# Denominators in another PSUM bank, interleaved output tiles and earlier preparation in an attention and two-layer-MLP kernel

## What was changed

There are three edits; nothing that is computed changes.

1. `sums_ds` puts the nine columns of sums for pairs 4 and up in the bank `sd`, behind the downsampled scores and the local denominators. `pe_scores_loc` no longer waits for `s_normd`; `pe_scores_ds`, one slot later, does.
2. In the last batch, PE takes the first three of four f steps of output tiles 0 and 1, then the fourth step of each, then tiles 2 and 3. The code for output tiles is now the function `pe_first_out`, and tile 1 has the waits of tile 0 too.
3. `act_last_batch` and `dve_last_batch` have the same work in other places: nearly all of it earlier, and unit 2's high part, which ACT made in group 0 of pass 1's first chunk, is now made at the end of the last batch, ahead of that chunk.

```diff
-            return sc[:, LOC + DT * k:LOC + DT * (k + 1)]
+            first = DT * DS + 6 * TJ + DT * k
+            return sd[:, first:first + DT]
...
-            if i > PAIRS:
-                pe.wait_ge(s_normd, i)
             for t in range(2):
                 nc.tensor.matmul(sc[:, 512 * t:512 * t + LOC], ident16[:, :],
...
                 pe.wait_ge(s_subd, i)
                 pe.wait_ge(s_norml, i)
+            if i > PAIRS:
+                pe.wait_ge(s_normd, i)
...
+                for m in range(2):
+                    pe_first_out(pe, BATCH - 1, cp, m, 0, NF[0] - 1)
+                for m in range(2):
+                    pe_first_out(pe, BATCH - 1, cp, m, NF[0] - 1, NF[0])
+                for m in range(2, MT):
+                    pe_first_out(pe, BATCH - 1, cp, m, 0, NF[0])
...
                 for i in SPLIT_NEXT[ps].get(j, []):
-                    act_unit_hi(a, ps, i)
+
+                    if (ps, i) != (1, 2):
+                        act_unit_hi(a, ps, i)
...
             if cp == 1 and j == 4:
-                act_operand_hi(a, 0, 7)
-            if cp == 1 and j == 5:
-                act_operand_hi(a, 0, 3)
-            if cp == 1 and j == 6:
                 act_unit_hi(a, 1, 1)
+            if cp == 1 and j == 7:
+                act_unit_hi(a, 1, 2)
```

More of the change, by code:

```diff
@@ L948, in pe_mlp, with pe_first_out @@
             else:
[L949 to L964, removed]
+                pe_first_out(pe, it, cp, j - NF[0], part * NF[0] // 2, (part + 1) * NF[0] // 2)
+        def pe_first_out(pe, it, cp, m, f0, f1):
+            c = 2 * it + cp
+            pos = 2 * NF[0] + m
+            if f0 == 0:
+                if c == 0:
+                    pe.wait_ge(s_firstlo[NF[0] + m], 1)
+                wait_bank(pe, it, cp, pos)
+            _, _, a, _ = UNITS[0][NF[0] + m]
+            for f in range(f0, f1):
+                if m < 2 and f < NF[0] - 1:
+                    pe.wait_ge(s_hlo, hlo_count(c, f))
+                elif m < 2:
+                    pe.wait_ge(s_hlast, c + 1)
+                last = split_products(mlp_bank(it, pos), a + f * P, (h_hi[:, f, :], h_lo[:, f, :]),
+                                      f == 0, f == NF[0] - 1)
+            if f1 == NF[0]:
+                last.then_inc(s_out, 1)
         BANK_2, BANK_4 = bank(4, HALF), bank(7, HALF)
@@ L1083, in _ @@
             for cp in range(2):
-                for j in range(NF[0] + MT):
+                for j in range(NF[0]):
                     for part in range(2):
                         pe_mlp(pe, BATCH - 1, cp, j, part)
+                for m in range(2):
[4 more added lines that the diff above has]
+                    pe_first_out(pe, BATCH - 1, cp, m, 0, NF[0])
             for g in range(len(CHUNK_LIST)):
@@ L1356, in act_last_batch @@
         def act_last_batch(a, cp, j):
-            if cp == 0 and j == 4:
+            if cp == 0 and j == 3:
                 act_unit_hi(a, 1, 0)
-            if cp == 1 and j == 1:
+            if cp == 0 and j == 6:
                 act_operand_hi(a, 0, 2)
                 act_operand_hi(a, 0, 1)
-            if cp == 1 and j == 2:
                 act_operand_hi(a, 0, 5)
-            if cp == 1 and j == 3:
+            if cp == 0 and j == 7:
                 act_operand_hi(a, 0, 4)
                 act_operand_hi(a, 0, 6)
+            if cp == 1 and j == 0:
+                act_operand_hi(a, 0, 7)
+            if cp == 1 and j == 1:
+                act_operand_hi(a, 0, 3)
             if cp == 1 and j == 4:
-                act_operand_hi(a, 0, 7)
-            if cp == 1 and j == 5:
-                act_operand_hi(a, 0, 3)
-            if cp == 1 and j == 6:
                 act_unit_hi(a, 1, 1)
+            if cp == 1 and j == 7:
+                act_unit_hi(a, 1, 2)
         @block.scalar
@@ L1683, in dve_last_batch @@
         def dve_last_batch(d, cp, j):
+            if cp == 0 and j == 4:
+                dve_unit_lo(d, 1, 0)
             if cp == 0 and j == 5:
-                dve_unit_lo(d, 1, 0)
-            if cp == 1 and j == 0:
                 dve_operand_sum(d, 0, 5)
-            if cp == 1 and j == 1:
                 dve_operand_sum(d, 0, 6)
-            if cp == 1 and j == 2:
+            if cp == 0 and j == 6:
                 dve_operand_sum(d, 0, 4)
                 dve_operand_sum(d, 0, 7)
-            if cp == 1 and j == 3:
+            if cp == 0 and j == 7:
                 dve_operand_lo(d, 0, 2)
-            if cp == 1 and j == 4:
[L1697 to L1702, removed]
+                dve_operand_lo(d, 0, 1)
+            if cp == 1 and j == 0:
+                dve_operand_lo(d, 0, 5)
+            if cp == 1 and j == 1:
+                dve_operand_lo(d, 0, 4)
+            if cp == 1 and j == 2:
+                dve_operand_lo(d, 0, 6)
+            if cp == 1 and j == 4:
                 dve_operand_lo(d, 0, 7)
                 dve_operand_lo(d, 0, 3)
-            if cp == 1 and j == 7:
+            if cp == 1 and j == 5:
                 dve_unit_lo(d, 1, 1)
```

## The computation

```python
# attention: batch 4, heads 8, sequence 576, head size 64
q_d, k_d, v_d = means of q, k, v over 4 neighbouring positions      # 144 positions
out_d  = softmax(scale * q_d @ k_d.T) @ v_d                         # downsampled branch
scores = where(|i - j| < 4, scale * q @ k.T, -1e9)
out    = repeat(out_d, 4) + softmax(scores) @ v                     # local branch
x = out.reshape(2304, 512)
x = (silu(x @ w_gate) * (x @ w_val)) @ w_out      # w_gate, w_val 512 x 1536, w_out 1536 x 512
y = (relu(x @ w_in) ** 2) @ w_out2                # w_in 512 x 2048, w_out2 2048 x 512
```

## Where the time went without the edit

| | us |
|---|---|
| median of 3 runs | 983.1 |
| lowest, highest | 976.0, 985.01 |
| the profiled execution's own time | 981.25 |
| its span, first to last instruction | 979.5 |
| mean granted TensorE clock, share of full | 0.975 |
| PE busy | 923.8 (94% of the span) |
| DVE busy | 650.8 (66%) |
| ACT busy | 403.1 (41%) |
| POOL busy | 229.5 (23%) |

### Its profile

The page is one execution under the profiler, slowest core; times in us unless marked ns, Lnnn a source line. Parts: engine busy times, 40 slices in busy tenths (PEclk is TensorE's granted clock), DMA queues, the critical chain, the costliest instruction groups (busy, mean ns, idle before and its releaser), DMA issues.

```text
span 979.5 us, 17127 instructions
## 1 busy us (share of the span) xinstructions
PE 923.8 (94%) x6704; PEld 887.5 (91%) x6704; DVE 650.8 (66%) x1110; ACT 403.1 (41%) x733; POOL 229.5 (23%) x279
## 2 busy tenths in 40 slices
PE   5897898898999899999999999999999999999998
PEld 4586887787899899999999999999999999999998
DVE  6646355355436774778776679958597857687775
ACT  2544345335424544354644354524253433434331
POOL 5664434435225210032200031300141100112000
PEclk8779999999999999999999999999999999999999
DMA  6652223222124111133121132001123111212412
GB/s 191 191 153 80 75 87 89 75 87 64 47 77 127 37 42 34 32 97 97 33 98 33 65 98 97 1 1 33 31 84 100 46 33 33 76 33 76 129 66 65
DMA packets 70880, 71.36 MB, mean 73 GB/s; under 512 B 27280, under 2 KB 58000, under 8 KB 70800
## 3 DMA queue, kind: packets, MB, share of 16 engines
q1 hardware_dynamic: 68496, 65.55, 22.3%
q10 hardware_dynamic: 2304, 4.72, 1.3%
HBM read 56.10 MB, written 14.16 MB: 72 GB/s over the span
## 4 chain that ended last, share of the span: by engine, by line
PE 75%; DVE 13%; ACT 6%; issue 3%; SPq 2%; DMA 1%; ACTq 0%; DVEq 0%
PE mlp_ps L928 10%; PE mlp_ps L929 10%; PE mlp_ps L930 10%; PE sc L928 5%; PE sc L929 5%; PE sc L930 5%; PE xp L928 4%; PE xp L929 4%; PE xp L930 4%; PE sc L770 2%; PE sd L928 2%; PE sd L929 2%; PE sd L930 2%; PE tr L928 2%; DVE w_lo L1516 2%
## 5 line engine op out<-in xcount | busy, mean ns | idle before, releaser
L1297 ACT ACTIVATE wh_hi<-hbuf 128x384 fp32r<-128x384 f32 x144 | 72.3, 524 | 85.7 <-DVE hbuf L1580 61.1
L689 POOL TENSOR_TENSOR w_raw<-w_raw 128x256 f32<-128x256 f32 x16 | 19.7, 1230 | 354.4 <-DMA w_raw<-w_in 354.4
L1588 DVE TENSOR_TENSOR wh_lo<-hbuf,wh_hi 128x384 fp32r<-128x384 f32 x144 | 76.5, 563 | 24.2 <-ACT wh_hi L1297 20.6
L1543 DVE TENSOR_TENSOR ring<-ring_raw,ring 128x768 fp32r<-128x768 f32 x96 | 91.6, 977 | 0.0
L1246 ACT ACTIVATE ring<-ring_raw 128x768 fp32r<-128x768 f32 x96 | 75.1, 836 | 26.2 <-DVE ring_raw L1537 25.9
L928 PE MATMUL mlp_ps<-ring,w_hi 128*128 128x384 f32 x240 | 80.6, 336 | 1.9 <-DVE vbuf L1556 1.3
L930 PE MATMUL mlp_ps<-ring,w_lo 128*128 128x384 f32 x240 | 80.2, 334 | 0.0
L929 PE MATMUL mlp_ps<-ring,w_hi 128*128 128x384 f32 x240 | 80.2, 334 | 0.0
L928 PE MATMUL mlp_ps<-wh_hi,w_hi 128*128 128x384 f32 x216 | 73.2, 339 | 3.3 <-DVE wh_lo L1588 2.2
L930 PE MATMUL sc<-wh_hi,w_lo 128*128 128x384 f32 x216 | 72.2, 334 | 0.0
L930 PE MATMUL mlp_ps<-wh_hi,w_lo 128*128 128x384 f32 x216 | 72.2, 334 | 0.0
(11 more groups left out here) (201 smaller groups left out, 2725.3 us busy)
## 6 DMA issues: line engine op xcount, KB each, us to landing
ring_raw<-x_whole SPq DMA_DIRECT2D x24, 384.0 KB, 3.6
ring_raw<-y_whole SPq DMA_DIRECT2D x24, 384.0 KB, 3.7
qk_sb<-qT SPq DMA_DIRECT2D x16, 288.0 KB, 3.0
qk_sb<-kT SPq DMA_DIRECT2D x16, 288.0 KB, 3.3
v_grp<-v SPq DMA_DIRECT2D x32, 144.0 KB
x_whole<-x_f ACTq DMA_DIRECT2D x16, 288.0 KB, 2.6
y_whole<-ypart SPq DMA_DIRECT2D x3, 1536.0 KB, 6.2
v_win<-v SPq DMA_DIRECT2D x64, 64.0 KB, 2.7
```

What stands on the lines that cost most here:

```text
L689: nc.gpsimd.tensor_tensor(block(5), block(7), block(4), ALU.add).then_inc(s_usum[i], 1)
L1297: nc.scalar.activation(hi[:, f, t, :], hbuf[:, e, :], ACT.Copy).then_inc(s_shhi, 1)
L1543: nc.vector.tensor_tensor(ring[:, SLOTS[g][p], 1, :, :], whole(g, p), ring[:, SLOTS[g][p], 0, :, :].bitcast(F32), ALU.subtract).then_inc(s ...
L1588: nc.vector.tensor_tensor(lo[:, f, t, :], hbuf[:, e, :], hi[:, f, t, :].bitcast(F32), ALU.subtract)\
```

## Forecast, written ahead of the run

PE bounds the kernel, busy 923.8 of 979.5 us, so only its waits and low clock give time. Slots 29.5 (22.0 waits, 7.5 clock) plus 3.8 at the end make 33.3 from 981.25: 948 us, range 942 to 959.

## Measured

Change in run time: -3.9%.

The changed kernel takes 943.84 us (median of 4 runs, 942.87 to 945.5) against 983.29 us (median of 4, 976.0 to 985.01): ratio 0.9614, 95% interval 0.9564 to 0.9665. The gain is 39 us between the medians; a gain of about 35 was forecast (948.0 against 983), with 942 to 959 us as the range. The two profiled executions, 981.25 and 945.5 us, differ by 35.75.

A forecast was written before the change was run, and what follows sets the result against it.

The forecast's parts named there:

- falls of the clock that stay: Rival, slots: the clock falls although the waits go; 955.5 us, chance 0.16.
- an end that gives nothing: Rival, pass 1's start: unit 2's sums or load hold ACT, or chunk 7's `h_lo` is late; 952 us, chance 0.08.
- a wait that only moves: Rival, slots: PE waits instead at the `probs_d` transposes or downsampled scores; 977.5 us, chance 0.05.
- waits in the slots: Attention slots: PE's waits for the normalisation before local scores, 23.0 us, go except 1.0; 22.0 us gained.
- falls of the clock: Attention slots: five falls of PE's clock behind those waits, 1.5 us each, vanish; 7.5 us gained.
- passage into pass 1: Last batch to pass 1: group 1's product 2 starts 3.8 us earlier, all of edit 2 included.
- The new wait in the first slot: First slot `j` = 4: PE waits 1.0 us for `h_lo` in place of 4.7.
- The wait for the bank of tile 3: Chunk 7's fourth product, last batch: a new PE wait of 0.25 us, given also as 0.2 to 0.3.
- The one at product 6: Group 0 of pass 1: a new PE wait of 0.9 us, released by ACT's copy of product 1.
- the row's price: Unit 2's four POOL sums: 1.45 us each beside busy DVE, 5.8 us, against 8.1 by the lockout rule.
- the same time for the median: Whole kernel: 948 us, summed from the profiled execution, kept for the median, though that execution lies 1.9 below its median.
- The rival "slower": Slots: PE with fewer pauses is granted 1.2 GHz for long; 948 + 85 = 1033 us if throughout, chance 0.03.

The follow-up runs named there:

- fillers: Kernel before, with 8 or 18 extra unused matmuls on PE ahead of the waiting local scores of pairs 5 to 15: 973.92 us, ratio 0.9933.
- the second profile: The changed kernel profiled again, nothing altered: 658.16 us from product 2 of group 1 to the end, against 658.06 before.
- edit 2 alone: Kernel before with only the first output tiles of the last batch interleaved: 981.19 us, ratio 1.0.
- edit 3 alone: Kernel before with only pass 1's first operands and units prepared in other places: 980.28 us, ratio 0.9985.
- the low parts: Changed kernel with both small repairs, DVE making low parts of output weights 5 and 6 in slots 2 and 4 instead of 3: 943.38 us.

## Afterwards

### Why the prediction was right, and where its terms were off

The mechanism held: the edits add up as forecast, the rivals (falls of the clock that stay, an end that gives nothing, a wait that only moves, a lower clock under denser work) are each refuted by the profile after: 1.00 in the slots, 4.3 us in the passage, no wait at `probs_d` in the slots. By terms, in us:

| term of the sum | forecast | measured | from |
|---|---|---|---|
| waits in the slots | 22.0 | 22.5 | fillers against the changed kernel |
| falls of the clock | 7.5 | 8.4 | before against fillers |
| passage into pass 1 | 3.8 | 4.3 | windows |
| behind it | 0 | 0.65 | windows; chance (658.16 in the second profile) |
| what the median gains beyond the profiled execution | 1.85 | 3.7 | 983.1 - 981.25; 39.45 - 35.75 |

- *Waits.* I added up the idle column (2.83, 1.39). Between starts the same waits are 2.93 and 1.47 us, since the modelled end of the matmul in front hides part of the gap. The new wait in the first slot was 0.9, forecast 1.0. DVE's room before the `probs_d` transposes was 0.5, forecast 0.7, which cost nothing here.
- *Clock.* 1.6 a fall instead of 1.5, and 0.4 us for restarts behind the waits that had no fall. That five falls of this size were there is the profile's count and not a constant: in another profile one fall cost 2.8 (19.13 - 16.35).
- *Passage.* The wait for the bank of tile 3 was 0.3, as forecast. The one at product 6 was 0.4 instead of 0.9: POOL's four sums took 5.25 us, not 5.8, because the first started at 277.58, just ahead of DVE's first low part (277.64), and took 0.74; so ACT was through 0.7 us earlier. Here the row's price stood against the rule's, 5.8 us against 8.1, and the row was nearer: the largest sum was 1.72 where the estimate by the rule was 2.0 for each. By that rule (the Trainium skill, SBUF — State Buffer, "Who interferes with whom") the two engines lock each other out for whole instructions. The trace agrees that both slow down, POOL from 0.74 to between 1.34 and 1.72 and DVE's low part of an operand from 0.95 to about 1.45. Why the sums took less than the estimate was not tried; DVE's pauses between operations were not in it.
- *Median.* The largest miss. I kept the same time for the median, with a profiled execution 2.0 us below it before (981.25 against 983.29); after, the profiled one was the slowest of four, 1.7 above. One account is that the median of before carries more falls than its profiled execution, so that edit 1 had more to take away. This is not shown: three profiles with the old waits (before, edit 2 alone, edit 3 alone) have five falls each, and slots of 187.51, 187.52 and 188.91 us. The other is chance in four runs: the start of the slots moves by 5.6 us between profiles, in kernels with and without the change. Which it is stays open.
- *The rival "slower".* Its price was reckoned wrong. If a stretch takes twice its time at 1.2 GHz, 170 us of slots would cost about 170 more and not 85. It did not come, and the forecast does not rest on it.

What I said would show it did: no idle before L758, no clock under 1.00 from 60 to 240 us, 31.0 us for eight slots (31.4 forecast), no wait for `h_lo` in the last batch, none in the slots at `probs_d`. The wait before product 6 came too, less than half as long as forecast.

### What to carry to other kernels

A short wait on PE can cost more than its length: look at the granted clock right behind it, and count the fall as part of the wait. When a stretch gets shorter, look also at what stands just in front of it: of the 1.4 us that the low parts gave, 0.6 had only moved there. Where two engines share a PSUM bank only because a few scratch columns were put there, move the columns to a bank that is written later in the order; that added no instruction and was worth 31 of 36 us here. When work is pulled ahead of a deadline, check each item against what it now stands in front of: unit 2's high part and DVE's sum for product 7 took back 0.4 and 0.3 us, which no timing but only the stretch in the trace could show.

### What was not expected of the hardware

Matmuls whose result nobody uses, put into PE's waits, made the kernel before 8 us faster (981.72 to 973.92 us) by keeping the granted clock at 1.00 in the slots, and waits as short as 1.39 us had a fall towards 1.2 GHz behind them in some cases and not in others (0.62 and 1.00 of full in the 4 us around them). The same trick ahead of the slots raised the clock of the first 60 us (0.50 to 1.00 from 16 to 30 us, 0.57 to 0.89 from 44 to 60 us) and gave no time.
